# Top-1 capacity-limited experts behind attention and an MLP: order of the experts' stages, third buffer for the activated tile, low halves of the weights on GpSimd

### What does this kernel compute?

```python
# x: 2304 tokens of 512, out of windowed attention and a dense MLP
def _moe2_ref(x, w_gate, w1, w2):          # D 512, 8 experts, hidden F 1024
    N, D = x.shape
    E = w_gate.shape[1]
    cap = N // E                            # 288
    logits = x @ w_gate
    order = np.argsort(-logits.flatten())
    assigned = -np.ones(N, dtype=np.int64)
    counts = np.zeros(E, dtype=np.int64)
    for idx in order:
        tok, e = (int(idx) // E, int(idx) % E)
        if assigned[tok] >= 0 or counts[e] >= cap:
            continue
        assigned[tok] = e
        counts[e] += 1
        ...
    out = np.zeros((N, D), dtype=np.float32)
    for e in range(E):
        mask = assigned == e
        h = np.maximum(x[mask] @ w1[e], 0.0)
        out[mask] = h @ w2[e]
    return out.astype(np.float32)
```

### What was edited?

The second product trails the first by two steps, with three buffers for the activated tile (`NE`). The transposes stand between the first product of a step and its relu, and so ahead of the second product. The one-hot of an expert's slots is made in two stages of their own, and an expert other than the first and the last is placed early in the routing of the next one. The splits of an expert's weights begin no sooner than 16 turns of the plan after their load is issued (`arrival`), and the gathers' landing is counted as 16 turns in place of 12. Of the low parts of the weights, the first four stay on VectorE, and all others are taken on GpSimd; before, every eighth of the later ones was VectorE's. The bias table moves to memory that is reused after the MLP.

```diff
@@ -36,7 +36,8 @@
 
 WAIT_LABEL, WAIT_REACH, WAIT_FULL, WAIT_HOT, WAIT_TOKENS = 5, 3, 1, 6, 2
 PACE = 4
-LEAD, LANDING = 8, 12
+LEAD, LANDING = 8, 16
+NE = 3
 W_LEAD = 10
 RING = 2 * CHUNK
 LEVELS_AT = np.cumsum([0, FANS[0], FANS[NHIGH], 2 * TT]).tolist()
@@ -164,7 +165,7 @@
 
     plan, have = [], set()
     gathers = []
-    landed = {}
+    landed, arrival = {}, {}
     freed = [None, None]
 
     def put(*item):
@@ -178,7 +179,7 @@
     def route(k):
         put("label", k)
         yield from rest(2)
-        if k > 2:
+        if k > 1:
             place(k - 1)
         yield from rest(WAIT_LABEL - 2)
         for lev in range(LEVELS):
@@ -194,12 +195,13 @@
         put("position", k)
         yield
         put("rank", k)
-        if k < 2:
+        for part in range(2):
+            yield
+            put("hot", k, part)
+        if k in (0, E - 1):
+            yield from rest(WAIT_HOT if k else 0)
             place(k)
-        yield from rest(WAIT_HOT)
-        if k == E - 1:
-            place(k)
-            yield from rest(WAIT_TOKENS)
+        yield from rest(WAIT_TOKENS)
 
     def place(k):
         put("place", k)
@@ -228,10 +230,11 @@
                     continue
                 if j1 == 0:
                     put("number", k1)
+                    arrival[k1] = LANDING if k1 else 0
                 put("load_e", issued)
                 issued += 1
             for h in range(2):
-                while ("gather", 0) not in have:
+                while ("gather", 0) not in have or arrival[k] > 0:
                     yield
                 put("split_e", n, h)
                 yield from rest(PACE if k else 1)
@@ -252,8 +255,9 @@
 
     def beside():
         next(routing, None)
-        for k in landed:
-            landed[k] -= 1
+        for left in (landed, arrival):
+            for k in left:
+                left[k] -= 1
         if gathers:
             gather_rows()
         next(loading, None)
@@ -264,7 +268,7 @@
 
     def experts():
         rows, turns = [], []
-        for m in range(E * F2T + 1):
+        for m in range(E * F2T + 2):
             k, f = divmod(m, F2T)
             if m < E * F2T:
                 if f == 0:
@@ -273,20 +277,20 @@
                         turn(*turns.pop(0), len(turns) % 2)
                         yield
                     turns += [(k + 1, d) for d in range(DT) if k < E - 1]
-                elif f > 1 and rows:
-                    write_rows(*rows.pop(0), (f + 1) % 2)
-                    yield
-                elif turns and landed.get(k + 1, 1) <= 0:
-                    turn(*turns.pop(0), (f + 1) % 2)
-                    yield
                 ready("split_e", k * PIECES + (1 if f < F2T // 2 else 3), 1)
-                b, before = on_bank(f % 2, "e_lo", m + 1)
+                b, before = on_bank(m % 2, "e_lo", m + 1)
                 for part in range(4):
                     plan.append(("e_up", k, f, part, before if part == 0 else None))
                     yield
+                if f > 2 and rows:
+                    write_rows(*rows.pop(0), (m + 1) % 2)
+                    yield
+                elif turns and landed.get(k + 1, 1) <= 0:
+                    turn(*turns.pop(0), (m + 1) % 2)
+                    yield
                 plan.append(("relu", k, f))
-            if m:
-                k, f = divmod(m - 1, F2T)
+            if m >= 2:
+                k, f = divmod(m - 2, F2T)
                 ready("split_e", k * PIECES + DT + f // 2, 1)
                 for o in range(DT):
                     plan.append(("e_down", k, f, o))
@@ -317,8 +321,7 @@
 
 def split_on_dve(i):
 
-
-    return i if i < DT else DT + max(0, (i - 2 * PIECES + 5) // 8)
+    return min(i, DT)
 
 
 def build(nc, a, out):
@@ -338,7 +341,6 @@
         bank = [root.enter_context(nc.psum_tensor(f"bank{i}", [P, 512], f32)) for i in range(8)]
 
         ident = sb("ident", [P, P], f32)
-        bias = sb("bias", [P, H, 3 * P], bf16)
         iota_e = sb("iota_e", [P, E], f32)
         alpha = sb("alpha", [P, F1T], f32)
         w_gate = sb("w_gate", [P, DT, E], f32)
@@ -347,6 +349,7 @@
         y_dram = nc.dram_tensor("y_rows", [N, D], f32, kind="Internal").ap()
 
         mid = ExitStack()
+        bias = sb("bias", [P, H, 3 * P], bf16, mid)
         raw = sb("raw", [P, NRAW, 3, 2 * P], f32, mid)
         q_hi, q_lo = (sb("q_" + n, [P, 2, 2, P], f32r, mid) for n in ("hi", "lo"))
         kv_hi, kv_lo = (sb("kv_" + n, [P, NKV, 2, 2, P], f32r, mid) for n in ("hi", "lo"))
@@ -368,7 +371,7 @@
         ew_stage = sb("ew_stage", [P, NSTAGE, 1024], f32, top)
         xg = sb("xg", [SLOTS, 2, SG, D], f32, top)
         xgT_hi, xgT_lo = (sb("xgT_" + n, [P, 2, DT, CAP], f32r, top) for n in ("hi", "lo"))
-        e_hi, e_lo = (sb("e_" + n, [P, 2, CAP], f32r, top) for n in ("hi", "lo"))
+        e_hi, e_lo = (sb("e_" + n, [P, NE, CAP], f32r, top) for n in ("hi", "lo"))
         oT = sb("oT", [P, DT, CAP], f32, top)
         o_row = sb("o_row", [SLOTS, SG, D], f32, top)
         before = sb("before", [P, P], bf16, top)
@@ -695,7 +698,7 @@
                             t.wait_ge(e_hi_done, k * F2T + f + 1)
                         if o == 0 and m == 2:
                             t.wait_ge(e_lo_done, k * F2T + f + 1)
-                        done = t.matmul(bank[2 + o][:, :CAP], w[:, k % 2, f, o * P:(o + 1) * P], x[:, f % 2, :],
+                        done = t.matmul(bank[2 + o][:, :CAP], w[:, k % 2, f, o * P:(o + 1) * P], x[:, (k * F2T + f) % NE, :],
                                         start=f == 0 and m == 0, stop=f == F2T - 1 and m == 2)
                     done.then_inc(e_down_done, 1)
 
@@ -808,10 +811,10 @@
                     s.activation(o_row[:, g, :], bank[b][:SLOTS, :], ACT.Copy).then_inc(o_kept, 1)
                 elif stage == "relu":
                     n = k * F2T + more[0]
-                    if n >= 2:
-                        s.wait_ge(e_down_done, DT * (n - 1))
+                    if n >= NE:
+                        s.wait_ge(e_down_done, DT * (n - NE + 1))
                     s.wait_ge(e_up_done, n + 1)
-                    s.activation(e_hi[:, n % 2, :], bank[n % 2][:, :CAP], ACT.Relu).then_inc(e_hi_done, 1)
+                    s.activation(e_hi[:, n % NE, :], bank[n % 2][:, :CAP], ACT.Relu).then_inc(e_hi_done, 1)
                 elif stage == "out":
                     if k:
                         s.wait_ge(o_turned, SG * k)
@@ -973,11 +976,12 @@
                     v.wait_ge(dve_own, at["in_group"])
                     v.tensor_tensor(hot_tok[:, :, :, 0], in_group, over_t(tile_at, SG), ALU.mult)
                     v.tensor_scalar_mul(hot_tok[:, :, :, 1], in_group, row_no)
+                elif stage == "hot":
+                    part, = more
                     v.wait_ge(dve_own, at["slot_i"])
-                    for part in range(2):
-                        rows = slice(part * TT // 2, (part + 1) * TT // 2)
-                        v.tensor_tensor(hot[:, rows, :], slot_i[:, rows].unsqueeze(2).to_broadcast([P, TT // 2, SLOTS]),
-                                        slot_no.unsqueeze(1).to_broadcast([P, TT // 2, SLOTS]), ALU.is_equal).then_inc(r_hot, 1)
+                    rows = slice(part * TT // 2, (part + 1) * TT // 2)
+                    v.tensor_tensor(hot[:, rows, :], slot_i[:, rows].unsqueeze(2).to_broadcast([P, TT // 2, SLOTS]),
+                                    slot_no.unsqueeze(1).to_broadcast([P, TT // 2, SLOTS]), ALU.is_equal).then_inc(r_hot, 1)
                 elif stage == "place":
                     v.wait_ge(r_tok, k + 1)
                     v.tensor_reduce(tok_idx[:, k, :], tok.rearrange("p (g c) -> p g c", c=2), AX.X, ALU.add).then_inc(r_idx, 1)
@@ -990,7 +994,7 @@
                 elif stage == "relu":
                     n = k * F2T + more[0]
                     v.wait_ge(e_hi_done, n + 1)
-                    v.scalar_tensor_tensor(e_lo[:, n % 2, :], bank[n % 2][:, :CAP], 0.0, e_hi[:, n % 2, :], ALU.max,
+                    v.scalar_tensor_tensor(e_lo[:, n % NE, :], bank[n % 2][:, :CAP], 0.0, e_hi[:, n % NE, :], ALU.max,
                                            ALU.subtract).then_inc(e_lo_done, 1)
 
                 elif stage == "out" and k == E - 1:
```

### What did one profiled run look like?

The page is one execution under the profiler, slowest core; times in us unless marked ns, Lnnn a source line. Parts: engine busy times, 40 slices in busy tenths (PEclk is TensorE's granted clock), DMA queues, the critical chain, the costliest instruction groups (busy, mean ns, idle before and its releaser), DMA issues.

```text
span 985.4 us, 19254 instructions
## 1 busy us (share of the span) xinstructions
PE 896.3 (91%) x7088; PEld 793.6 (81%) x7088; DVE 518.9 (53%) x1814; ACT 419.9 (43%) x1178; POOL 415.0 (42%) x426
## 2 busy tenths in 40 slices
PE   4789999999999999999999999547998999999995
PEld 3668888888888888887888989446887888899995
DVE  5767557555555566565655423444465556743321
ACT  6766455444444445454443221041343334345531
POOL 5678333323232332332332222061464656668731
PEclk9899999999999999999999999759799999999998
DMA  5443111111111101111100000062343445446401
GB/s 193 130 135 116 38 39 44 39 33 33 38 34 38 33 18 55 33 50 38 34 22 1 2 22 1 30 194 85 112 135 113 156 126 156 137 146 201 152 17 33
DMA packets 35277, 74.18 MB, mean 75 GB/s; under 512 B 4688, under 2 KB 4848, under 8 KB 35184
## 3 DMA queue, kind: packets, MB, share of 16 engines
q1 hardware_dynamic: 30864, 62.59, 20.2%
q0 software_dynamic: 3072, 9.44, 3.1%
q10 hardware_dynamic: 1248, 0.92, 0.3%
HBM read 63.50 MB, written 9.44 MB: 74 GB/s over the span
## 4 chain that ended last, share of the span: by engine, by line
PE 78%; DVE 13%; issue 3%; DMA 2%; POOL 2%; ACT 1%; ACTq 0%; SPq 0%; DVEq 0%; POOLq 0%
PE bank L557 21%; PE bank L570 17%; PE bank L681 10%; PE bank L698 9%; PE bank L536 5%; PE bank L512 4%; PE bank L525 4%; PE bank L608 3%; DVE prob L861 2%; DVE hot L979 2%; DVE hid L894 2%; PE bank L585 1%; DVE pT_lo L878 1%; DMA xg<-y_rows,tok_idx 1%; PE bank L662 1%
## 5 line engine op out<-in xcount | busy, mean ns | idle before, releaser
L1043 POOL TENSOR_TENSOR h_lo<-hid,h_hi 128x256 fp32r<-128x256 f32 x144 | 106.3, 738 | 339.6 <-ACT h_hi L756 339.4
L894 DVE TENSOR_SCALAR hid<-bank,alpha 128x256 f32<-128x256 f32 x144 | 69.6, 483 | 225.7 <-PE bank L557 225.4
L756 ACT ACTIVATE h_hi<-hid 128x256 fp32r<-128x256 f32 x144 | 60.0, 417 | 279.0 <-PE bank L570 274.0
L1015 POOL TENSOR_TENSOR w_lo<-ew_stage,w_hi 128x512 fp32r<-128x512 f32 x110 | 139.0, 1284 | 80.6 <-ACT w_hi L793 80.0
L570 PE MATMUL bank<-wo_hi,h_hi 128*128 128x512 f32 x288 | 118.6, 412 | 0.0
L570 PE MATMUL bank<-wo_hi,h_lo 128*128 128x512 f32 x288 | 113.7, 395 | 0.0
L570 PE MATMUL bank<-wo_lo,h_hi 128*128 128x512 f32 x288 | 113.0, 392 | 0.0
L557 PE MATMUL bank<-x_hi,wi_hi 128*128 128x256 f32 x576 | 96.0, 289 | 0.0
L557 PE MATMUL bank<-x_lo,wi_hi 128*128 128x256 f32 x576 | 92.7, 284 | 0.0
L557 PE MATMUL bank<-x_hi,wi_lo 128*128 128x256 f32 x576 | 92.7, 283 | 0.0
L793 ACT ACTIVATE w_hi<-ew_stage 128x512 fp32r<-128x512 f32 x128 | 77.4, 622 | 32.4 <-DMA ew_stage<-moe_w 32.3
(11 more groups left out here) (133 smaller groups left out, 2014.7 us busy)
## 6 DMA issues: line engine op xcount, KB each, us to landing
ew_stage<-moe_w SPq DMA_DIRECT2D x64, 512.0 KB, 3.8
raw<-qkv SPq DMA_DIRECT2D x40, 384.0 KB, 3.1
y_rows<-w_raw SPq DMA_DIRECT2D x18, 256.0 KB, 2.0
w_raw<-moe_w_in SPq DMA_DIRECT2D x16, 256.0 KB, 3.2
w_raw<-moe_w_out SPq DMA_DIRECT2D x16, 256.0 KB, 2.9
bias<-c_bias ACTq DMA_DIRECT2D x1, 768.0 KB, 5.9
xg<-y_rows,tok_idx POOLq DMA_INDIRECT x24, 3.2
result<-o_row,tok_idx POOLq DMA_INDIRECT x24, 3.2
```

The costliest lines, as they stand in the source:

```text
L756: s.activation(h_hi[:, n % 2, :], hid[:, n % 2, :], ACT.Copy).then_inc(h_hi_done, 1)
L894: step(v.tensor_scalar(hid[:, k, :], h, 0.0, alpha[:, f:f + 1], ALU.min, ALU.mult))
L1015: eng.tensor_sub(half_of(w1_lo, w2_lo, n, h), ew_stage[:, n % NSTAGE, h * D:(h + 1) * D], half_of(w1_hi, w2_hi, n, h)).then_inc(signal, 1)
L1043: g.tensor_sub(h_lo[:, n % 2, :], hid[:, n % 2, :], h_hi[:, n % 2, :]).then_inc(h_lo_done, 1)
```

### How long did it take before?

| | before |
|---|---|
| time, median of 3 runs | 988.39 us (986.49 to 988.86) |
| profiled execution, its time | 987.16 us |
| its span in the profile | 985.4 us |
| mean granted TensorE clock | 0.963 |
| TensorE matmul busy | 896.3 us, 91% of the span |
| VectorE, ScalarE, GpSimd busy | 518.9, 419.9, 415.0 us |

### What was predicted before the run?

TensorE was taken to bound the kernel, losing time in gaps: 14 us of gaps plus 3.5 us of clock less 2 us for transposes is 15.5 us, so 973 us from 988.4, between 966 and 982 us.

### Did it help?

The edit saved 1.2% of the run time.

| | before | after |
|---|---|---|
| time, median | 988.62 us (986.49 to 989.25) | 978.32 us (978.07 to 981.02) |
| ratio, 95% interval | | 0.9884 (0.9855 to 0.9912) |
| span of the profiled execution | 985.4 us | 976.5 us |
| TensorE busy; span less busy | 896.3; 89.1 us | 899.0; 77.5 us |
| mean granted clock | 0.963 | 0.963 |

The change is faster: by 1.2% by the ratio. A ratio and its interval are estimated from the runs of both kernels, without a run that is over 1.5% above the fastest of its kernel, and the ratio is not the quotient of the medians, which is 0.9896 here. The span fell by 8.9 us: TensorE stood idle 11.6 us less, and its matmuls, the same 7088, took 2.7 us more. So all of the gain is closed gaps, and none is clock.

A forecast was written before the change was run, and what follows sets the result against it.

The forecast's parts named there:

- four stretches: 680 to 706, 706 to 756, 756 to 880 and 880 to 938 us: TensorE idle 6.8, 5.2, 5.3 and 4.0 us.
- The wait for the weight load at 682 us: 680 to 706 us: a 3.7 us weight load holds ScalarE, the relu behind it; 5 of 6.8 us come back.
- Low parts on VectorE: 880 to 938 us: a 3.3 us low part at 903.8 us delays the relu's low half; 3 of 4.0 us return.
- 3.5 of the 5.2 us from 706 to 756 us, and 2.5 of 5.3 us from 756 to 880 us: TensorE's gaps in the two middle stretches, blamed on other engines' work ahead in order: 3.5 and 2.5 us come back.
- The clock gives 3.5 us: 680 to 880 us: fewer gaps bring more granted clock, a third of the 3.4, 3.5 and 3.7 us shortfalls.
- The transposes ahead of the second product cost 2 us: Transposes have one product instead of two before their bank is wanted again; 2 us taken off the gain.
- The way to the slower side: GpSimd's added 17 us makes weights 2.5 us late for each of seven experts: 995 us; chance of slower 0.04.
- The gap term: 680 to 938 us: of TensorE's 21.3 us idle, 14 us come back.

### Why was the prediction right, and where its terms were wrong?

**The main cause of the gain is that the work on the next expert's weights no longer stands, in program order, ahead of what TensorE waits for.** With only that made (splits held back until the load has landed, all later low parts on GpSimd) the kernel took 978.06 us, a ratio to the kernel before of 0.9885 (0.9847 to 0.9922), where the whole change gave 0.9884 in its first comparison (988.6 to 978.3 us) and 0.9941 (984.06 us) beside that run. TensorE's idle time went from 89.1 to 80.9 us by the weight work alone and to 77.5 us by the whole change. Part of the close match is the clock, which was better in the runs of the weight work. Three runs on one chip with the same mean granted clock, 0.960, took 989.2 us before, 980.9 us with the weight work alone and 978.8 us with the whole change: by these single runs the weight work is about 8 of 10 us.

The rest of the change is not idle, but it overlaps with the weight work. With only the second product two steps behind (the lag) and the transposes after the first product, the kernel took 983.45 us, a ratio of 0.9921 (0.9892 to 0.9950): about as much as either half of the weight work alone (0.9932 and 0.9935). The three ratios can't be added, for they close in part the same gaps. On top of the weight work the same step took 1.5 us from the idle time (80.9 to 79.4 us) and nothing that shows from the time (981.31 us, a ratio of 0.9915 in place of 0.9885). The one-hot in two stages with later placing and landing took 5.0 us from the idle time on top of the weight work (to 75.9 us), and its time is unsettled: 978.13 us in one comparison, 987.47 us in another.

The forecast was 973 us, from 966 to 982, and faster. The time was 978.3 us: inside the range, with two thirds of the forecast gain. The mechanism, an order that lets weight work hold up what TensorE waits for, was right for two of the four stretches in which the forecast counted gaps. Step by step:

- *The wait for the weight load at 682 us holds ScalarE, and the relu behind it; 5 of 6.8 us come back.* Right: ScalarE's stop fell from 10.3 to 1.4 us and the gap from 6.8 to 2.2 us. With the holding back as the only change the gap fell to 3.7 us and the time to 984.33 us, beside 990.21 us for the kernel before. It has a price that the forecast left out: TensorE then waited once, for 2.3 us, for a low part on GpSimd, also with the low parts moved; in the whole change this wait does not appear.
- *Low parts on VectorE hold the relu's low half; 3 of 4.0 us come back from 880 to 938 us.* Right and a little small: 4.0 us came back, in the whole change as well as with only the low parts moved (984.67 us, beside 990.21). But it isn't only the order. The same operation on VectorE took 0.69 us at the median and 3.31 us at 903.8 us, where GpSimd was at four low parts in a row. The instructions of this line in the kernel before, and its timeline around 903 us:

```profile
L1015 DVE TENSOR_TENSOR w_lo<-ew_stage,w_hi x18: 676/686/3307, 644.5 to 934.0; 128x512 fp32r<-128x512 f32 x18
```

```profile
901.53 5.00 POOL L1015 TENSOR_TENSOR w_lo<-ew_stage,w_hi 128x512 fp32r<-128x512 f32 x4
...
903.78 3.31 DVE L1015 TENSOR_TENSOR w_lo<-ew_stage,w_hi 128x512 fp32r<-128x512 f32 x1 [0.58 <-ACT w_hi L793]
```

  The three numbers behind x18 are the least, median and longest ns; GpSimd's four took 1.25 us each, as always in this trace. They ended at 906.53 us, VectorE's at 907.09, 0.56 us later: VectorE's subtraction got almost nowhere until GpSimd's whole run of four was over, not only the one under way. The other seven slow ones after 700 us, of 0.95 to 3.09 us, all end 0.55 to 0.57 us behind a run of GpSimd's too, and the five that took 0.68 or 0.69 us met none. So VectorE pays when GpSimd is already at work, and moving 14 low parts to GpSimd took away 14 chances of a stop of up to several us. The Trainium skill, page "GPSIMD Engine Reference", section "Specifications", says that GpSimd's ways into SBUF are shared with VectorE, with contention for, among others, VectorE instructions with two SBUF inputs. This one reads two, and the trace agrees: 3.31 against 0.69 us.
- *3.5 of the 5.2 us from 706 to 756 us, and 2.5 of 5.3 us from 756 to 880 us.* This is the step that failed. The gaps there became 5.3 and 4.1 us, so nothing and 1.2 us came back, in place of 6. The forecast took these gaps for the weights'; they are for the most part (6.1 of 10.6 us) the routing's own work on VectorE, above all the one-hot of 1.9 us. In the kernel before it stood ahead of the low half of a transpose (3.2 us of TensorE's time, until 755.93 us) and twice ahead of the relu's low half (1.5 us until 788.77 us, 1.4 us until 818.78 us). The first of these two:

```profile
786.43 1.92 DVE hot L979 x2
788.35 0.38 DVE e_lo L993
788.73 0.04 issue
788.77 0.47 PE bank L650 x3
```

  With the weight work alone, TensorE still waits 3.7 us for the relu's low half from 756 to 880 us; with only the second product two steps behind and the transposes after the first product, no such wait shows. In the kernel after these waits are gone there, but two transposes of the third expert come only at the border of two experts, behind the one-hot and the labels: at 743 to 748 us TensorE stood 4.1 us there. From 756 to 880 us it waits 2.3 us, in five stops, for the one-hot itself.
- *The clock gives 3.5 us.* Wrong: the mean granted clock stayed 0.963, and the matmuls took 2.7 us more, 899.0 in place of 896.3 us. Fewer idle us did not bring more clock. The kernel with the least idle time, the whole change but with the second product one step behind, had 75.9 us idle, and still took 989.8 us in one run at 0.944 and 975.4 us in another at 0.961.
- *The transposes ahead of the second product cost 2 us, since their bank is wanted one product sooner.* Right as far as the waits of TensorE tell. The first product's waits for the low halves of transposes, from 657 to 965 us (us in total, times, longest), are 2.0 us in the change with the second product only one step behind and the transposes as before, and 4.0 us in the whole change:

```profile
PE bank L684 <- DVE xgT_lo L993: 2.0, 3, 1.1
```

```profile
PE bank L684 <- DVE xgT_lo L993: 4.0, 3, 2.2
```

  Added to the weight work alone, the lag and the later transposes raise these waits from 4.2 to 7.0 us; added to the kernel before, from 5.2 to 7.4 us, 4.2 us of it in one stop behind a low part that held VectorE for 4.17 us.
- *The way to the slower side: GpSimd, with 17 us more to do, comes late.* It didn't happen: GpSimd was busy 54.4 of 58 us from 880 to 938 us, and TensorE never waited there. GpSimd's own waits for ScalarE in that stretch went from 11.4 to 2.4 us; most of the added 10.2 us fitted into that. The 995 us of this rival did not add up either: weights late by 2.5 us for each of seven experts are 17.5 us, 1006 us from 988.4, and 995 us would need 11 us of gaps to return, not little.

The sum that the trace gives: 9.7 us of gaps from 680 to 938 us (in place of 14) and 1.9 us elsewhere, less 2.7 us of longer matmuls, is 8.9 us of span. The gap term was too large by 4 us and the clock term had the wrong sign. The 1.9 us elsewhere were no part of the forecast. They lie ahead of the experts' first product, where TensorE's idle time was 57.0 us before and 55.1 us after; that product began at 657.6 us before, at 656.3 us after, and in the other eight traces anywhere from 656.9 to 659.9 us. No run shows that the change did that, so they are luck.

Open is what sets the granted clock of a run. With the weight work alone it was 0.960 to 0.969, with the whole change 0.947 to 0.963; with the lag and the later transposes on top of the weight work it was 0.960 to 0.964, and with the one-hot in two stages and the later placing and landing on top of it, in 13 runs, 0.941 to 0.967. The runs of a kernel differ too much in it to charge it to a part.

### What carries over to other kernels?

Where an in-order engine does background work beside work that the bottleneck waits for, put the background work in the list only where its input has surely arrived, and on the engine that nobody waits for: two such edits gave most of the gain here. A second step of slack for the awaited result closes part of the same gaps, so try each alone and on top of the other. Ask of each gap which item stood ahead of the awaited one; gaps that look alike had different owners, and the weight edits left those of the routing. Judge variants by idle time and clock apart: here the clock moves a run by 7 to 8 us for 0.01, as much as a part of the change was worth.

### What did the runs show of the hardware?

- A VectorE subtraction with two SBUF inputs of 128x512 took 0.69 us alone. When it began during a back-to-back run of the same operation on GpSimd, it ended only 0.55 to 0.57 us after that run, in all eight cases of the kernel before from 700 us on; the longest took 3.31 us there, and 4.26 us in the kernel with only the lag changed. GpSimd's took 1.26 to 1.31 us each in the kernel before. GpSimd can pay too: twice in the kernel with only the lag changed, VectorE's took 1.07 us (from 893.90 and 921.84 us), ending between two of GpSimd's, and GpSimd's second took 1.65 us.
- The granted clock can stay at the lower level, 1.2 GHz, while TensorE is nearly always busy. In the change with the second product one step behind it was 0.50 from 703 to 713 us; what went before were stops of 0.75, 0.60 and 0.46 us between 700 and 704 us, one by one shorter than gaps of the kernel before. These are TensorE's rows just ahead (start, us, what, in brackets the idle time before it):

```profile
699.96 0.72 PE L653 MATMUL bank<-ident,xg 96*128 96x96 f32 x6
701.42 0.47 PE L653 MATMUL bank<-ident,xg 96*128 96x96 f32 x3 [0.75 <-DVE xgT_lo L993]
702.49 0.47 PE L653 MATMUL bank<-ident,xg 96*128 96x96 f32 x3 [0.60 <-DVE xgT_lo L993]
...
703.95 0.61 PE L684 MATMUL bank<-xgT_hi,w_hi 128*128 128x288 f32 x1 [0.46 <-DVE xgT_lo L993]
```

  The Trainium skill, page "TensorE: Matmul & The Clock Gate", section "A second HAM failure mode: psum-queue depth-cycling", tells of a kernel whose frequent micro-idles between groups of matmuls made the gate swing between its two levels. These rows would fit it; that the micro-idles were the cause was not tried.
- The same kernel on one chip differs by about 0.8 us for each 0.001 of mean granted clock: the kernel before took 984.7 us at 0.965 and 994.4 us at 0.953. A line through all 46 of its runs beside the other kernels, on three chips, gives 0.73 us.
